# Where ScalarE rounds a gated tile and VectorE takes its low part: at the end of the same step instead of the start of the next

### What is the reference?

```python
for t in range(S):
    cur = np.einsum('bhd,bhe->bhde', u[None] * kt, vt)
    y[:, :, t] = np.einsum('bhd,bhde->bhe', rt, state + cur)
    state = wt[:, :, :, None] * state + np.einsum('bhd,bhe->bhde', kt, vt)
...
h = x @ w_in                      # first MLP
g = np.where(h >= 1, h, np.where(h <= -1, 0.0, (h + 1) ** 2 / 4))
x = g @ w_out
h = x @ w_in                      # second MLP, with its own weights
g = h * (1.0 / (1.0 + np.exp(-1.702 * h)))
return g @ w_out
```

### What does the change do?

On ScalarE `high_part` of a step (g_hi) was called at the start of the next step, behind what the step had after its gate: attention work and the rounding of weights and of loaded x. Now it stands directly behind the gate of its own step, ahead of that work. On VectorE `low_part` (g_lo) likewise stands directly behind the gate, ahead of the step's splits of weights and x; VectorE's attention work stood between `low_part` of the step before and the gate, and it still does. Waits, buffers and operations are the same. The two calls after the loops, for the last step, fall away.

```diff
--- before.py
+++ after.py
@@ -639,13 +639,11 @@
                     for t in tiles:
                         for f in range(FS):
                             s = t.step(f)
-                            if f > 0 and not t.raw:
-                                high_part(s - 1, t, f - 1)
-                            elif t.index > raws:
-                                high_part(s - 1, tiles[t.index - 1], FS - 1)
                             if f == 2 and t.index > 0:
                                 read_acc(tiles[t.index - 1])
                             gate(s, t, f)
+                            if not t.raw:
+                                high_part(s, t, f)
                             if chunked:
                                 for stage, c in due.get(s, ()):
                                     if stage == "result_hi":
@@ -660,7 +658,6 @@
                                 split_hi(n)
                             if f == 6 and t.index + 1 in loads:
                                 split_x_hi(tiles[t.index + 1])
-                    high_part(END - 1, LAST, FS - 1)
                     wait(act, stored, 16 * stores[LAST.index])
                     for m in (0, 2):
                         wait(act, last_down, m + 1)
@@ -848,10 +845,6 @@
                     for t in tiles:
                         for f in range(FS):
                             s = t.step(f)
-                            if f > 0 and not t.raw:
-                                low_part(s - 1, t, f - 1)
-                            elif t.index > raws:
-                                low_part(s - 1, tiles[t.index - 1], FS - 1)
                             if f == 2 and t.index > 0:
                                 read_acc(tiles[t.index - 1])
                             if chunked:
@@ -871,6 +864,8 @@
                                     elif stage == "queries":
                                         queries(c)
                             gate(s, t, f)
+                            if not t.raw:
+                                low_part(s, t, f)
                             for n in lo_slots.get(s, ()):
                                 if n in on_dve:
                                     split_lo(n)
@@ -880,7 +875,6 @@
                                 set_flag()
                             if f == 6 and t.index + 1 in loads:
                                 split_x_lo(tiles[t.index + 1])
-                    low_part(END - 1, LAST, FS - 1)
                     wait(dve, stored, 16 * stores[LAST.index])
                     wait(dve, last_down, 2)
                     nc.vector.tensor_copy(acc_out[:, 1, :], acc_ps[1][:, 0:N]).then_inc(acc_read_dve, 1)
```

### Where does the old version spend its time?

How to read it: one execution, slowest core, us unless ns; L and a number is a source line. 1 busy time by engine, 2 the same in 40 slices (tenths; PEclk the granted TensorE clock), 3 DMA queues, 4 the chain that set the end, 5 groups by cost and what they waited for, 6 DMA issues and landing times.

```text
span 1033.3 us, 17345 instructions
## 1 busy us (share of the span) xinstructions
PE 947.2 (92%) x6530; PEld 911.3 (88%) x6530; DVE 510.9 (49%) x849; ACT 550.0 (53%) x1105; POOL 189.0 (18%) x173
## 2 busy tenths in 40 slices
PE   3888887888898998989999999999999999999997
PEld 2888776878788887888889999999999999999997
DVE  4456665555555555555554476343434343434332
ACT  1887655565665566665666796333334333333332
POOL 4344432223222222223221022000000000000000
PEclk9999999999999999999999999999999999999999
DMA  9321212212122121122120343010101010101000
GB/s 339 114 64 56 63 56 71 76 57 70 58 80 83 60 78 56 56 78 76 36 79 9 108 122 108 1 46 1 46 1 48 1 46 1 47 1 47 5 20 25
DMA packets 37719, 61.68 MB, mean 60 GB/s; under 512 B 3136, under 2 KB 26368, under 8 KB 37632
## 3 DMA queue, kind: packets, MB, share of 16 engines
q1 hardware_dynamic: 37632, 60.53, 18.3%
HBM read 48.82 MB, written 9.44 MB: 56 GB/s over the span
## 4 chain that ended last, share of the span: by engine, by line
PE 58%; ACT 12%; DVE 11%; DMA 8%; issue 8%; SPq 2%; POOL 0%; DVEq 0%; ACTq 0%; POOLq 0%
PE acc L990 25%; PE hid L965 25%; DMA rkw<-in_rkw 8%; DVE suffix L682 2%; SPq L367 2%; DVE a_sb L718 2%; ACT act_c L616 2%; PE att L937 2%; PE att L931 2%; DVE act_r L779 2%; ACT g_hi L597 2%; ACT act_c L614 2%; DVE x_r L733 1%; ACT squares L566 1%; ACT rk_hi L576 1%
## 5 line engine op out<-in xcount | busy, mean ns | idle before, releaser
L965 PE MATMUL hid<-x_r,w_hi 128*128 128x384 f32 (+1 forms) x1536 | 380.1, 330 | 14.3 <-DVE act_r L779 14.3
L965 PEld LDWEIGHTS hid<-x_r,w_hi 128*128 128x128 f32 x1536 | 271.6, 188 | 21.0 <-DVE act_r L779 12.3
L990 PE MATMUL acc<-g_hi,w_hi 128*128 128x384 f32 (+1 forms) x768 | 256.9, 334 | 6.8 <-DVE g_lo L788 3.9
L990 PE MATMUL acc<-g_lo,w_hi 128*128 128x384 f32 (+1 forms) x768 | 252.3, 328 | 0.0
L990 PE MATMUL acc<-g_hi,w_raw_r 128*128 128x384 f32 (+1 forms) x768 | 252.2, 328 | 0.0
L965 PE MATMUL hid<-x_r,w_raw_r 128*128 128x384 f32 (+1 forms) x768 | 252.0, 328 | 0.0
L788 DVE TENSOR_TENSOR g_lo<-act_r,g_hi 128x384 fp32r<-128x384 f32 (+1 forms) x256 | 166.7, 651 | 170.6 <-ACT g_hi L597 170.6
L597 ACT ACTIVATE g_hi<-act_r 128x384 fp32r<-128x384 f32 (+1 forms) x256 | 130.4, 509 | 225.1 <-DVE act_r L779 150.2
L621 ACT ACTIVATE act_r<-hid 128x384 f32<-128x384 f32 x128 | 63.0, 492 | 178.6 <-PE hid L965 178.6
L990 PEld LDWEIGHTS acc<-g_hi,w_hi 128*128 128x128 f32 x768 | 144.9, 189 | 12.9 <-DVE g_lo L788 4.9
L782 DVE TENSOR_TENSOR act_r<-hid,act_r 128x384 f32<-128x384 f32 x128 | 71.3, 557 | 163.1 <-ACT act_r L621 163.0
(11 more groups left out here) (82 smaller groups left out, 758.0 us busy)
## 6 DMA issues: line engine op xcount, KB each, us to landing
rkw<-in_rkw SPq DMA_DIRECT2D x23, 770.5 KB, 4.4
vv<-in_v SPq DMA_DIRECT2D x24, 512.0 KB, 3.9
w_raw<-in_weights SPq DMA_DIRECT2D x32, 384.0 KB, 4.7
x_scratch<-acc_out SPq DMA_DIRECT2D x24, 192.0 KB, 2.5
rkw<-x_scratch SPq DMA_DIRECT2D x24, 192.0 KB, 3.5
out<-acc_out SPq DMA_DIRECT2D x7, 576.0 KB, 3.3
x_r<-x_r SPq DMA_DIRECT2D x44, 48.0 KB, 2.2
out<-acc_out SPq DMA_DIRECT2D x3, 192.0 KB, 1.9
```

Source lines behind the costliest of these rows:

```text
L965: last = nc.tensor.matmul(h, w, x[:, kc, part, 0:t.width], start=kc == 0 and n == 0, stop=kc == KC - 1 and n == 2)
L990: last = nc.tensor.matmul(acc, w, g[:, f % WR, 0:t.width], start=f == 0 and n == 0, stop=f == FS - 1 and n == 2)
```

### How long did it take before?

| | before |
|---|---|
| median of 3 runs | 1041.41 us (1036.55 to 1041.86) |
| the profiled execution | 1037.29 us, span 1033.3 us |
| PE busy in the span | 947.2 us (92%) |
| ACT busy | 550.0 us (53%) |
| DVE busy | 510.9 us (49%) |
| POOL busy | 189.0 us (18%) |
| PE busy, 180 to 280 / 280 to 380 / 380 to 480 us | 85.6 / 92.6 / 90.2 us of 100 |
| PE busy, 480 to 560 / 560 to 640 / 640 to 1033 us | 73.8 of 80 / 79.1 of 80 / 386.2 of 393 us |

### What was expected?

TensorE was taken to set the pace of both halves. +2 us in the attention half and +4 us in the last tile of the first MLP made about +5 us: 1045 us, range 1026 to 1058 us.

### Faster or slower?

Slower: a run takes 0.85% more time than it did.

| | before | after |
|---|---|---|
| median | 1041.18 us (1036.55 to 1043.38, 10 runs) | 1049.55 us (1043.64 to 1054.62, 10 runs) |
| ratio | | 1.0085, 95% interval 1.0061 to 1.0110 |
| the profiled execution | 1037.29 us, span 1033.3 us | 1048.86 us, span 1045.0 us |
| PE busy | 947.2 us | 958.9 us |
| mean granted clock of TensorE | 0.988 | 0.972 |

The change makes the kernel slower, by 0.85% or 8.4 us in the medians. The profiled executions lie 11.7 us apart in span; the profiled execution of the kernel before was one of its shorter ones.

What follows compares the result with a forecast made beforehand.

Steps and rivals of the forecast that it cites:

- the state comes early: Attention half: g_hi, g_lo, state and next rkw load about 2 us earlier, saving up to 35 us of TensorE waits.
- the chunk's transposed keys come late: Attention half: k_nat about 1.8 us later, stalling TensorE's scores about 2.3 us in each of 16 chunks, 37 us.
- a step that also rounds a weight slot gets longer: Last tile of the first MLP: 3.13 us becomes about 3.67 us; over 12 steps 6.5 us before slack.
- +2 and +4 us: Attention half: gain and loss nearly cancel, +2 us; last tile of the first MLP: weight rounding steps, +4 us.
- the second MLP unchanged: Second MLP: only the few splits of x move between gate and rounding, so no change expected.
- The 2 us of slack: Last tile of the first MLP: about 2 us of the 6.5 us lengthening is absorbed, leaving +4 us.
- The prediction's way to the other side: Attention half: scores late anyway in many chunks, k_nat rarely last, about half of 35 us kept, about 1026 us.

### Why was the prediction right, and which terms were off?

The prediction was 1045 us, within 1026 to 1058 us, with slower as the likeliest side; 1049.55 us was measured, against 1041.18 us before. The direction held, and so did three mechanisms: the state comes early, the chunk's transposed keys come late, and a step that also rounds a weight slot gets longer. The sum didn't: +8.4 us was measured, its terms of +2 and +4 us were put together as about +5 us, and the 1045 us lie only 3.6 us above the 1041.41 us that it started from. The term that was mis-sized is the one of the weight steps. It had the second MLP unchanged, which missed 1.7 us, and it left out the lower clock of TensorE behind long stalls (a mean of 0.972 against 0.988 before).

The names: act_c and act_r are the two stages of the gate, ScalarE's and VectorE's; g_hi is the rounded gate and g_lo its remainder. k_nat is ScalarE's copy of a chunk's transposed keys, diag_y and the state are VectorE's parts of the attention, rkw is a chunk's loaded inputs, and the scores are the attention products of TensorE that wait for the state and for k_nat.

**The main cause.** In the last tile of the first MLP ScalarE rounds one weight slot in each step from step 148 on. Before, that rounding filled the 0.62 us in which VectorE makes act_r, and a step was full at 3.12 us, just TensorE's own pace (the 111 steps from 176 on took 346.32 us, 3.12 us each). With g_hi directly behind the gate ScalarE stands idle for those 0.62 us and a step takes 3.66 us. With the old order put back in the 16 steps that round a weight slot (148 to 163) alone, the rest of the change kept, the kernel took 1042.78 us, a ratio to the kernel before of 0.9999 (0.9972 to 1.0027), where the whole change has 1.0085 (1.0061 to 1.0110). These steps account for the net loss, within the 3 us of that interval. The profiles agree: steps 144 to 176 took 101.8 to 102.2 us in the three executions with the old order there and 111.1 to 111.2 us in the three with the new one.

**Their term of the sum: +4 us forecast, +9.3 us in the trace.** The forecast took 12 such steps at 0.54 us each and took off about 2 us for slack. The size per step was right (3.67 us forecast, 3.66 us found), and so was 12 x 0.54 = 6.5 us. Three things were missed. One step of the tile also rounds the next tile's x: ScalarE's gap from gate to gate there was 3.99 us before, and the steps behind it caught up at 2.92 to 2.98 us each; after, it is 4.71 us, and the steps behind it stay at 3.65 us, so that this 1.0 us is no longer made good. That explains the 7.6 us by which steps 144 to 160 grew. The 2 us of slack that were taken off had no measurement behind them and weren't saved. And the weight steps don't end with the tile: four more, 160 to 163, lie in the next one, the first of the second MLP. As I read the trace, which no run tests by itself, the debt was carried there, where ScalarE reads the output banks behind g_hi and w_hi; TensorE waited 2.6 us for them:

```profile
641.21 0.63 PE L984 MATMUL acc<-g_hi,w_hi 128*128 128x384 f32 x1 [2.61 <-ACT acc_out L605]
```

In the kernel before, its longest wait for those banks there was 0.5 us. Behind the wait of 2.6 us it ran 3.4 us at a granted clock of 0.54, of it the stretch from 641.5 to 644.0 us at 0.50. The columns are the stretch, its length, the busy us of PE, PEld (weight loads), DVE, ACT and POOL with their counts, the granted clock, the DMA share and GB/s:

```profile
636.00:641.00 5.00, 2.31 (x12) 1.69 (x11) 3.55 (x6) 3.26 (x8) 0.41 (x2) 1.00 0.25 82
641.00:644.40 3.40, 3.19 (x10) 3.22 (x11) 1.79 (x4) 2.09 (x5) 1.59 (x1) 0.54 0.49 138
644.40:650.00 5.60, 5.60 (x34) 5.60 (x33) 1.59 (x4) 2.25 (x4) 1.36 (x1) 0.98 0.45 127
```

Steps 160 to 176 thus took 1.7 us more, and all of it went with the order in the weight steps: with the old order put back there they took 49.81 us, against 49.82 us before.

**The gain from the early state.** The prediction said that g_hi ahead of the attention work lets g_lo, the state and the next rkw load come about 2 us earlier, and that the waits of TensorE that hang on them (35 us from 180 to 560 us) go. They went: of 14.4 us for the state, 11.4 us for diag_y and 9.3 us for act_r, only 1.9 and 0.8 us were left, for the latter two. The load did come earlier: VectorE's waits for it in that stretch fell from 56.5 to 19.5 us.

**The loss from the late k_nat.** It said that k_nat would come 1.8 us later and stall the scores for 2.3 us in each of 16 chunks, 37 us in all. k_nat came 1.9 us later, and from 180 to 560 us, which hold those 16 chunks, the stalls were 32.9 us in 13 waits, 2.5 us each; 2.0 us in 4 waits had been there before. That k_nat itself holds the scores back is shown by the run of the changed kernel with k_nat alone moved ahead of g_hi: its wait fell from 32.9 to 18.3 us, none grew in its place, and the kernel took 1016.25 us, 2.2% less than the one before. The prediction's way to the other side, about 1026 us if k_nat were rarely last, did not come true: k_nat was last in 13 chunks of that stretch.

**Their balance: +2 us forecast.** With the weight steps in the old order, the measured effect of all the rest is 0.9999 (0.9972 to 1.0027), thus zero within about 3 us. But it is a balance of three terms and not of two, so it is in part luck that the forecast comes so near. The prediction counted the microseconds of waiting and left out what TensorE does behind a wait. From 180 to 560 us TensorE's waits for k_nat, state, diag_y and act_r sum to 37.1 us before and 35.6 us after, yet the mean granted clock of the whole run fell from 0.988 to 0.972. The lower level in the traces is 0.50 (from 427 to 432 us in the changed kernel, for one), so in time at that level this is 2 x 0.012 x 1033 = 25 us before and 2 x 0.028 x 1045 = 59 us after; windows of 0.5 us, summed, give 24 and 59 us. What it cost is seen in steps 32 to 144, where TensorE has the same instructions: its idle time fell from 51.7 to 47.2 us, its busy time rose from 423.1 to 428.8 us, and the steps took 1.2 us more. (Over the whole span busy time rose by 11.7 us, but a part of that lies in the weight steps at a clock of 1.00, so that number isn't the price of the clock alone.) With five unused matmuls put into each of these stalls, and k_nat as late as before, the clock was 0.985 and the time 1042.89 us, 6.7 us less than the changed kernel. So the price of the stall was more than its length. How much of the gain by the early state went to the late k_nat itself and how much to the clock behind it isn't separated to the microsecond: the filler only shortened the rest, it didn't remove it. Nor is the clock the cause of the net loss: with the old order in the weight steps alone it was 0.969 in the profiled execution, no higher than in the changed kernel, and the loss was gone.

Behind a stall the changed kernel's matmuls of 384 columns followed one another after 0.32 us at the clock of 0.50, and after 0.17 us at 1.00. From that, the 34 us more of slow time would cost about 17 us, as an estimate; the busy time of TensorE rose by 11.7 us over the whole span and by 5.7 us in steps 32 to 144, less than that, and the measurement decides.

**VectorE's part** (g_lo ahead of the weight splits) was taken as worth nothing in the sum. Alone it measured 1.0016 (0.9996 to 1.0037), no effect that the interval shows.

**The second MLP** was forecast unchanged. From step 176 on it was: 346.32 us both before and after. Its first tile, steps 160 to 176, was not: it took 51.52 us in place of 49.82 us, all of it with the order of g_hi and the weight rounding in its first four steps and the twelve before them.

### What carries over to other kernels?

When an operation that needs another engine's answer is pulled ahead of independent work, look at the time between question and answer: here 0.62 us in which that work used to run. It costs nothing where the engine has room in a step and nobody waits for the work pushed back, and most of the gap, every step, where it has no room (3.12 to 3.66 us); so cost it stage by stage, and let the independent operation that somebody waits for (here k_nat) fill the gap. With k_nat in it the kernel took 2.2% less than before the change. Slack counted off a stretch is only worth something if the next stretch doesn't need it back: follow the debt to the next place where the two engines meet.

### What did the runs show of the hardware?

Equal sums of waiting did not cost the same. In the kernel before, many short stalls (from 180 to 560 us the state's 14.4 us in 12 waits and diag_y's 11.4 us in 10; ahead of the scores 0.5 to 1.3 us each from 280 us on) left the granted clock at 1.00 from 280 to 560 us. Of its two waits of 2.33 us, which ended at 190.14 and 211.53 us, the clock was at the lower level behind the first (0.53 from 190 to 192 us) and at 1.00 behind the second (211.5 to 217 us). In the changed kernel each of 13 chunks from 180 to 560 us has one stall of 2.4 to 3.2 us, and the clock fell behind eight of them. Here it fell:

```profile
423.00:426.00 3.00, 1.16 (x7) 0.83 (x5) 0.60 (x2) 2.31 (x6) 1.26 (x2) 1.00 0.65 175
426.00:432.80 6.80, 6.24 (x29) 5.85 (x30) 4.77 (x8) 2.64 (x5) 1.19 (x1) 0.52 0.15 58
432.80:436.00 3.20, 3.20 (x19) 3.20 (x19) 0.00 (x0) 1.43 (x3) 0.00 (x0) 0.96 0.00 0
```

TensorE had stood still for 2.40 us before 426.56 us; the stretch of 6.8 us has a clock of 0.52, and 0.50 from 427 to 432 us. One matmul of 384 columns then followed the next after 0.32 us, and after 0.17 us once the clock was back. Behind which stalls it falls isn't fixed by their length: with the old order in the weight steps and the same attention half, it fell behind the stall that began at 277.1 us (0.50 from 279.5 to 285 us), where the changed kernel's (278.6 us) left it at 1.00 (281 to 286 us); both stalls were 2.40 us long. The ten runs of the changed kernel had mean clocks from 0.967 to 0.976 and spread over 11.0 us, those of the kernel before over 6.8 us.
